# Attention with its normalisation moved behind the transfer to memory, and one transpose unit fewer

## The chip, the core and the metric

The kernel runs on one core of a Trainium2 chip. The core has a matrix engine (TensorE, PE in the profile, with its weight loads as PEld), VectorE (DVE), ScalarE (ACT), GpSimd (POOL) and SyncE (SP), which issues transfers; the engines run on their own and wait for each other through semaphores. The metric is the device time of one execution in microseconds, the median of several.

## What is computed

Three layers follow each other: attention with a threshold, a dense layer, and a mixture of experts with one expert per token.

```python
def _attn_ref(q, k, v, tau):                       # q, k, v: (4, 8, 576, 64)
    scores = matmul(q, k^T) / sqrt(64)
    thresh = max(scores, axis=-1) - tau            # tau = 0.02
    scores = where(scores >= thresh, scores, -1e9)
    attn = exp(scores - max(scores))
    attn = attn / (sum(attn) + 1e-9)
    return matmul(attn, v)

def _moe_ref(x, w_in, w_out):                      # x: (2304, 512), w_in: (512, 2048)
    h = x @ w_in
    return (h - tanh(h)) @ w_out

def _moe2_ref(x, ...):                             # 8 experts, 512 -> 1024 -> 512
    # each token: its best expert, scaled by a softmax weight and a sigmoid gate
```

## The kernel before

Everything is float32. Products that need accuracy split an operand into a rounded part (`hi`) and the rest (`lo`) and add three products, or stack the two parts of q on 128 partitions.

**Attention.** The 32 heads are 16 pairs; an iteration (`ITERS` = 8) works on two pairs, in nine groups (`GROUPS`). A group has two score tiles of 128 queries by 576 keys, `a` = 0 and 1, each in its own two banks of PSUM. The middle group (`g == NK`, NK = 4) holds the last 64 queries of both pairs, so its score tiles take twice the products. For each tile, VectorE takes the row maximum (L1021) and one small operation (L1026) that makes the threshold and the negated, scaled maximum; ScalarE computes the exponential with it (L891); VectorE masks and sums the row (L1032). TensorE transposes the result by products with an identity (L631, four per tile, and one for the 64 last keys of both tiles, L639), ScalarE copies the transposes to SBUF (L900, L903), and TensorE multiplies with v (L667). To normalise, VectorE adds EPS and takes the reciprocal (L1037, L1042), TensorE spreads the reciprocals over partitions by two products (L645; L642 in the middle group), and VectorE multiplies the output by them (L1054).

The stages run skewed: TensorE's program for group g is scores of tile 0, four transposes of group g-1, scores of tile 1, the products with v of group g-2, four transposes of group g-1, and the tail transpose with the `rinv` products. A score tile may be written when the mask has read its last use (`prob_ready`); transposes wait for the mask and for the copy of their bank. The order on each engine is written out by hand, and every engine works through its list in order.

GpSimd loads q and k of the next iteration (L384, L386) once the scores of that pair are done, subtracts to get the low parts of q (L395, four pieces over 64 partitions) and k (L402), and does the same for a piece of `w_in` (L430). Of the first pair, VectorE subtracts k and GpSimd q, before TensorE can begin. SyncE loads the raw copies, stores the finished pair (`x_t`, in DRAM) and so on, in one list.

**Dense layer.** Six blocks of 384 tokens, sixteen steps f each: twelve products give `h` (L718), ScalarE takes tanh (L925), VectorE subtracts (L1110) and splits, nine products with `w_out` follow two steps later (L726). x comes from DRAM twice, as raw values through SyncE and rounded through GpSimd's queue (`load_x`, L264), and GpSimd subtracts (`split_x`, L486). In the first block VectorE also splits a piece of `w_out` in each step, ahead of that step's g.

**Experts.** Gating, a table of tiles and eight experts follow; none of their steps changes.

## Time and profile before

| | |
|---|---|
| time, median of 3 runs | 1089.21 us (1087.46 to 1091.64) |
| the profiled execution | 1092.08 us, its span 1090.5 us |
| busy over the span | PE 1024.0, PEld 879.8, DVE 553.1, ACT 333.8, POOL 402.6 us |
| first score product, first product of the dense layer | 15.67 us, 329.92 us |
| one iteration, 152.56 to 190.73 us | PE 37.35, DVE 35.67, ACT 24.70, POOL 19.19 us busy |

The profiled execution is 2.9 us above the median. A product counts as busy until its modelled end, so the sum of PE says little on how close TensorE is to its limit; the starts of the weight loads (PEld), which run ahead of the products, tell better where it pauses. VectorE is over 90% busy in the first third of the span and 20 to 50% after it. "issue" as the reason of an idle time means that the profile shows nothing the engine waited for. A row of several instructions ("x4") is merged: its time runs from the first start to the last end.

### The profile page before, as it was taken

The numbers are of one execution on the slowest core, as the hardware profiler recorded it, in microseconds if no ns is written. First come the engines' busy times: TensorE is split into PE (matmuls) and PEld (weight loads), VectorE is DVE, ScalarE is ACT, GpSimd is POOL, SyncE is SP. The second block draws the span as 40 slices with busy tenths as digits, with TensorE's granted clock in tenths as the row PEclk, the third lists the DMA queues.
The fourth block names the chain that finished last, engine by engine and source line by source line (L and its number), as shares of the span: only waits on it lengthen the run. The fifth ranks groups of instructions, "written<-read, shape, count | busy, mean of one in ns | idle before, by whom it ended". The sixth has DMA issues, their size and how long they took to land.

```text
span 1090.5 us, 21877 instructions
## 1 busy us (share of the span) xinstructions
PE 1024.0 (94%) x6809; PEld 879.8 (81%) x6810; DVE 553.1 (51%) x1423; ACT 333.8 (31%) x621; POOL 402.6 (37%) x410
## 2 busy tenths in 40 slices
PE   3999999999999999999999999998399999999894
PEld 3788888888888989989898898997288888888783
DVE  3899999999985543434334434343323222232221
ACT  2666666666661111121111111212022222222120
POOL 5546354454622010120200301004576665757540
PEclk9999999999999999999999999999599999999998
DMA  7675656567425250030300300005698778787510
GB/s 220 188 239 150 204 177 208 163 200 222 147 51 147 68 145 1 21 67 1 87 0 0 87 0 29 1 1 200 204 412 308 250 240 275 247 263 241 192 69 19
DMA packets 60929, 156.53 MB, mean 144 GB/s; under 512 B 10590, under 2 KB 22878, under 8 KB 56800
## 3 DMA queue, kind: packets, MB, share of 16 engines
q1 hardware_dynamic: 34688, 74.51, 22.0%
q0 software_dynamic: 23184, 76.05, 21.6%
q10 hardware_dynamic: 3024, 5.53, 1.6%
q8 instruction: 21, 0.34, 0.1%
q14 instruction: 12, 0.10, 0.0%
HBM read 139.78 MB, written 17.59 MB: 144 GB/s over the span
## 4 chain that ended last, share of the span: by engine, by line
PE 75%; DVE 12%; DMA 5%; issue 3%; POOL 1%; POOLq 1%; ACT 0%; SPq 0%; DVEq 0%
PE psum L718 18%; PE psum L726 17%; PE psum L860 10%; PE psum L840 9%; PE psum L620 7%; PE psum L667 5%; DVE rowmax_sb L1021 4%; DVE prob L1032 4%; PE psum L631 4%; DMA w_sb<-w_experts 2%; PE psum L645 1%; PE psum L771 1%; PE psum L850 1%; DVE thr L1026 1%; DMA out<-y_out,y_tok 1%
## 5 line engine op out<-in xcount | busy, mean ns | idle before, releaser
L543 POOL TENSOR_TENSOR w_sb<-w_raw,w_sb 128x1024 f32 (+1 forms) x64 | 150.8, 2386 | 90.7 <-DMA w_sb<-w_experts 90.7
L1110 DVE TENSOR_TENSOR g<-psum,tanh 128x384 f32<-128x384 f32 x96 | 53.4, 557 | 231.3 <-ACT tanh L925 231.2
L891 ACT ACTIVATE prob<-psum,thr 128x576 f32<-128x576 f32 x144 | 106.8, 742 | 127.2 <-DVE thr L1026 127.2
L925 ACT ACTIVATE tanh<-psum 128x384 f32<-128x384 f32 x96 | 47.2, 492 | 292.4 <-PE psum L718 292.4
L718 PE MATMUL psum<-x_hi,win_hi 128*128 128x384 f32 x384 | 132.5, 345 | 1.3 <-DVE g L1110 1.3
L718 PE MATMUL psum<-x_hi,win_lo 128*128 128x384 f32 x384 | 129.2, 336 | 0.0
L718 PE MATMUL psum<-x_lo,win_hi 128*128 128x384 f32 x384 | 128.9, 336 | 0.0
L620 PE MATMUL psum<-klo,qst 128*128 128x288 f32 x320 | 104.8, 344 | 25.3 <-POOLq L462 15.7
L519 POOL DMA_INDIRECT routed<-rows,slot x18 | 19.2, 1066 | 294.4 <-DVE slot L1180 290.8
L840 PE MATMUL psum<-w_sb,xt_hi 128*128 x368 | 119.3, 405 | 2.8 <-DVE xt_lo L1256 2.3
L860 PE MATMUL psum<-w_sb,ht_hi 128*128 x368 | 116.6, 398 | 4.5 <-DVE ht_lo L1262 4.0
L1021 DVE TENSOR_REDUCE rowmax_sb<-psum 128x1 f32<-128x576 f32 x144 | 108.7, 755 | 23.7 <-PE psum L620 23.7
L1032 DVE SCALAR_TENSOR_TENSOR prob<-psum,thr,prob 128x576 f32<-128x576 f32 x144 | 116.5, 809 | 0.4
L726 PE MATMUL psum<-wout_hi,g_lo 128*128 128x512 f32 x288 | 114.0, 396 | 0.0
L726 PE MATMUL psum<-wout_lo,g_hi 128*128 128x512 f32 x288 | 113.6, 394 | 0.0
L726 PE MATMUL psum<-wout_hi,g_hi 128*128 128x512 f32 x288 | 112.6, 391 | 0.9 <-DVE g_lo L1115 0.6
L620 PEld LDWEIGHTS psum<-klo,qst 128*128 128x128 f32 x320 | 61.7, 193 | 40.1 <-DVE prob L1032 17.8
L631 PE MATMUL psum<-ident,prob 128*128 128x128 f32 x576 | 91.6, 282 | 0.3 <-ACT probt L900 0.3
L620 PE MATMUL psum<-khi,qst 128*128 128x288 f32 x320 | 90.9, 300 | 0.0
L840 PEld LDWEIGHTS psum<-w_sb,xt_hi 128*128 128x128 f32 x368 | 68.6, 191 | 18.7 <-issue 3.7
L860 PEld LDWEIGHTS psum<-w_sb,ht_hi 128*128 128x128 f32 x368 | 68.2, 190 | 18.5 <-issue 5.2
L667 PE MATMUL psum<-probt,vm 128*64 128x128 f32 (+1 forms) x1280 | 80.6, 269 | 0.5 <-ACT tailt L903 0.5
(149 smaller groups left out, 1806.5 us busy)
## 6 DMA issues: line engine op xcount, KB each, us to landing
w_raw<-w_experts SPq DMA_DIRECT2D x64, 512.0 KB, 4.8
w_sb<-w_experts POOLq DMA_DIRECT2D x32, 1024.0 KB, 9.4
raw<-qk SPq DMA_DIRECT2D x16, 640.0 KB, 5.1
khi<-qk POOLq DMA_DIRECT2D x16, 640.0 KB, 5.3
qst<-qk POOLq DMA_DIRECT2D x16, 576.0 KB, 4.4
xr<-routed ACTq DMA_DIRECT2D x21, 257.0 KB, 5.2
raw<-qk SPq DMA_DIRECT2D x16, 288.0 KB, 4.2
x_t<-xpair SPq DMA_DIRECT2D x16, 288.0 KB, 2.2
```

The lines of the kernel that those rows point to most:

```text
L543: pool.tensor_tensor(w_sb[:, columns(o + EW, CH)], raw_part[:, n * CH:n * CH + CH], w_sb[:, columns(o, CH)], ALU.subtract).then_inc(wlo_re ...
L620: last = pe.matmul(score[a][:, half, :], q_stationary(s, h, t), k[:, h, o:o + HALF], start=j == 0, stop=j == len(terms) - 1)
L631: last = pe.transpose(pt[a][:, k * P:k * P + P], prob[g % 3][:, o + k * P:o + k * P + P], ident[:, :])
L667: last = pe.matmul(ot[a * HD:a * HD + HD, out_at:out_at + width], st, mv, start=k == 0, stop=k == NK)
L718: last = pe.matmul(hps[f % 2], w[:, o:o + P], x[:, c, :], start=c == 0 and n == 0, stop=c == DC - 1 and n == 2)
L726: last = pe.matmul(yps[j], g[f % 4][:, t], w[:, f * D:f * D + D], start=f == 0 and n == 0, stop=f == FC - 1 and n == 2)
L840: last = pe.matmul(h3[b], x[:, c * P:c * P + P], w_sb[:, bass.ds(o + lo, BANK)], start=c == 0 and n == 0, stop=c == DC - 1 and n == 2)
L860: last = pe.matmul(y3, h[:, f * P:f * P + P], w_sb[:, bass.ds(o + lo, D)], start=f == 0 and n == 0, stop=f == EC - 1 and n == 2)
L891: act.activation(two(prob[g % 3][:, a * SEQ:a * SEQ + SEQ]), score[a], ACT.Exp, bias=thr[:, a, 1:2], scale=SCALE).then_inc(exp_ready, 1)
L1021: dve.tensor_reduce(rowmax_sb[:, a:a + 1], score[a], AX.XY, ALU.max).then_inc(max_ready, 1)
L1032: dve.scalar_tensor_tensor(tile, score[a], thr[:, a, 0:1], tile, ALU.is_ge, ALU.mult, accum_out=rowsum[:, a, 0:1]).then_inc(prob_ready, 1)
L1110: dve.tensor_tensor(g_sb[f % 2][:, :], hps[f % 2], tanh_sb[f % 2][:, :], ALU.subtract).then_inc(g_ready, 1)
```

## The change

The output of attention is left unnormalised when it is stored. Each mask leaves its row sum in a column of its own (`rowsum`, 18 columns an iteration). Once an iteration, VectorE adds EPS to the 18 columns, TensorE transposes them with one product behind the first score tile of group 2, VectorE takes the reciprocals (18x128), and SyncE stores them in DRAM (`inverse`). The dense layer loads x and, spread over 64 partitions a head, the reciprocals; VectorE multiplies them, ScalarE rounds, VectorE subtracts, in the steps f = 3 to 12 of the block before (`X_SCALE`, `X_HIGH`, `X_LOW`). For the first block GpSimd does it.

SCALE is multiplied into q: by GpSimd in place behind its subtraction, which is one instruction now; for the first pair by ScalarE, with VectorE's subtraction behind it. The exponential then needs only the negated maximum and no longer waits for the threshold. The threshold is a sum over two columns, -(-max + tau), by `tensor_reduce`; the second one stands behind the first mask. Transposes come in two units, of four (512 columns) and five (640); the second is ahead of the products with v. ScalarE copies two units instead of three and also the output (`copy_out`), from PSUM to `xpair`. Some small arrays of the expert table share the space of `yt`.

```diff
-            def normalise(it, g):
-...
-                    last = dve.tensor_tensor(xpair[s][:, t * P:t * P + P], ot[:, 0:P], tailt[r][:, P:2 * P], ALU.mult)
...
             def threshold(it, g, a):
                 dve.wait_ge(max_ready, TILES * it + 2 * g + a + 1)
-                dve.scalar_tensor_tensor(thr[:, a, :], cmul[:, :], rowmax_sb[:, a:a + 1], cadd[:, :], ALU.mult, ALU.add).then_inc(thr_ready, 1)
+                dve.tensor_reduce(thr[:, a:a + 1], negmax[:, a, :], AX.X, ALU.add, negate=True).then_inc(thr_ready, 1)

             def mask(it, g, a):
-                dve.wait_ge(exp_ready, TILES * it + 2 * g + a + 1)
+                n = TILES * it + 2 * g + a
+                dve.wait_ge(exp_ready, n + 1)
+                dve.wait_ge(thr_ready, n + 1)
                 tile = two(prob[g % 3][:, a * SEQ:a * SEQ + SEQ])
-                dve.scalar_tensor_tensor(tile, score[a], thr[:, a, 0:1], tile,
-                                         ALU.is_ge, ALU.mult, accum_out=rowsum[:, a, 0:1]).then_inc(prob_ready, 1)
+                dve.scalar_tensor_tensor(tile, score[a], thr[:, a:a + 1], tile,
+                                         ALU.is_ge, ALU.mult, accum_out=rowsum[:, columns(n, 1)]).then_inc(prob_ready, 1)
+
+            def add_eps(it):
+                dve.wait_ge(prob_ready, TILES * it + TILES)
+                dve.tensor_scalar(sum_eps[:, 0:TILES], rowsum[:, columns(TILES * it, TILES)], EPS, None, ALU.add).then_inc(eps_ready, 1)
+
+            def inverses(it):
+                wait(dve, rinv_stored, 64 * it)
+                dve.reciprocal(rinv[0:TILES, :], turned_sums[0:TILES, :]).then_inc(rinv_ready, 1)
...
             def exponentials(it, g, a):
                 n = TILES * it + 2 * g + a
-                act.wait_ge(thr_ready, n + 1)
+                act.wait_ge(max_ready, n + 1)
...
                 act.activation(two(prob[g % 3][:, a * SEQ:a * SEQ + SEQ]), score[a], ACT.Exp,
-                               bias=thr[:, a, 1:2], scale=SCALE).then_inc(exp_ready, 1)
+                               bias=negmax[:, a, 0:1]).then_inc(exp_ready, 1)
...
             def group(it, g, start):
...
                 scores(it, g, 1)
+                if g >= 1 or not start:
+                    transposes(*before(it, g, 1), 1)
                 if g >= 2 or not start:
                     times_v(*before(it, g, 2))
-                if g >= 1 or not start:
-                    transposes(*before(it, g, 1), 1)
-                if g >= 1 or not start:
-                    transposes_tail(*before(it, g, 1))
...
             def split_q(it, s):
-                for a in range(2):
-                    for o in (0, HALF):
-...
+                pool.tensor_tensor(q_low, raw[s][HD:P, 0:2 * SEQ].rearrange("p (a n) -> p a n", a=2), q_low, ALU.subtract).then_inc(qlow_ready, 1)
+                pool.wait_ge(step_const, PHASE1_CONST)
+                pool.wait_ge(qlow_ready, 2 * it + s)
+                q = qst[s][:, :].rearrange("p (a n) -> p a n", a=2)[:, :, 0:SEQ]
+                pool.tensor_scalar(q, q, SCALE, None, ALU.mult).then_inc(qklo_ready[s], 1)
...
+            act.activation(first_q, first_q, ACT.Copy, scale=SCALE).then_inc(q_scaled, 1)
...
+            dve.scalar_tensor_tensor(first_low, raw[0][HD:P, 0:2 * SEQ].rearrange("p (a n) -> p a n", a=2), SCALE, first_low,
+                                     ALU.mult, ALU.subtract).then_inc(qklo_ready[0], 1)
...
                     sp.dma_start(x_pairs[2 * it + s], xpair[s][:, :]).then_inc(x_stored[s], 16)
-
+                sp.wait_ge(rinv_ready, it + 1)
+                for s in range(2):
+                    o = s * 2 * (NK + 1)
+                    sp.dma_start(inverses[2 * it + s][:, 0:NK * P].rearrange("a (g n) -> g a n", n=P), rinv[o:o + 2 * NK, :]).then_inc(rinv_stored, 16)
+                    sp.dma_start(inverses[2 * it + s][:, NK * P:SEQ], rinv[2 * NK + s:2 * NK + s + 1, :].rearrange("p (a n) -> p a n", a=2)).then_inc(rinv_stored, 16)
...
+            def x_scale(k, s, c, loaded):
+                dve.wait_ge(x_loaded[s], 16 * X_PARTS * loaded)
+                dve.wait_ge(x_split, DC * k + c - 1)
+                dve.tensor_tensor(x_sb[c % 2][:, :], x_lo[s].bitcast(f32)[:, c, :], x_hi[s].bitcast(f32)[:, c, :], ALU.mult).then_inc(x_scaled, 1)
```

TensorE, the end of a group in the first iteration, from the last score product of tile 1 to the next group's first score product. `tailt` and `probt` are transposed tiles in SBUF. Before, then after:

```order
L620 MATMUL psum<-khi,qst 128x288
L667 MATMUL psum<-probt,vm 64x128 [waits norm_ready,copied]
L667 MATMUL psum<-probt,vm 64x128 x7
L667 MATMUL psum<-tailt,vt 64x128 x2
L631 MATMUL psum<-ident,prob 128x128 [waits copied,prob_ready]
L631 MATMUL psum<-ident,prob 128x128 x3
L639 MATMUL psum<-ident,prob 128x128 [waits copied,rinv_ready]
L645 MATMUL psum<-ident,rinv 64x128 x2
L620 MATMUL psum<-klo,qst 128x288 [waits prob_ready]
```

```order
L630 MATMUL psum<-khi,qst 128x288
L644 MATMUL psum<-ident,prob 128x128 [waits copied,prob_ready]
L644 MATMUL psum<-ident,prob 128x128 x4
L663 MATMUL psum<-probt,vm 64x128 [waits out_copied,copied]
L663 MATMUL psum<-probt,vm 64x128 x7
L663 MATMUL psum<-probt,vt 64x128 x2
L630 MATMUL psum<-klo,qst 128x288 [waits prob_ready]
```

The five transposes stand together ahead of the products with v, and the `rinv` products are gone.

VectorE, one group inside the loop over iterations; "ISA" and "REGISTER_ALU" are register instructions. Before, then after:

```order
L1021 TENSOR_REDUCE rowmax_sb<-psum 128x1 [waits scores_ready]
L1037 TENSOR_REDUCE rowsum_eps<-rowsum 128x2 [waits prob_ready]
L1026 SCALAR_TENSOR_TENSOR thr<-cmul,rowmax_sb,cadd 128x2 [waits max_ready]
L1040 ISA
L229 REGISTER_ALU [waits eps_ready]
L1042 RECIPROCAL rinv<-rowsum_eps 128x2 [waits transposed]
L1020 REGISTER_ALU
L1021 TENSOR_REDUCE rowmax_sb<-psum 128x1 [waits scores_ready]
L1026 SCALAR_TENSOR_TENSOR thr<-cmul,rowmax_sb,cadd 128x2 [waits max_ready]
L1032 SCALAR_TENSOR_TENSOR prob,rowsum<-psum,thr,prob 128x576 [waits exp_ready]
L1054 TENSOR_TENSOR xpair<-psum,tailt 128x128 [waits pv_ready]
L1032 SCALAR_TENSOR_TENSOR prob,rowsum<-psum,thr,prob 128x576 [waits exp_ready]
```

```order
L1046 TENSOR_REDUCE negmax<-psum 128x1 [waits scores_ready]
L1054 TENSOR_REDUCE thr<-negmax 128x1 [waits max_ready]
L1045 REGISTER_ALU
L1046 TENSOR_REDUCE negmax<-psum 128x1 [waits scores_ready]
L1062 ISA [waits thr_ready,exp_ready]
L1062 SCALAR_TENSOR_TENSOR prob,rowsum<-psum,thr,prob 128x576
L1054 TENSOR_REDUCE thr<-negmax 128x1 [waits max_ready]
L1062 ISA [waits thr_ready,exp_ready]
L1062 SCALAR_TENSOR_TENSOR prob,rowsum<-psum,thr,prob 128x576
```

Three vector instructions are gone, the second threshold is behind the first mask, and each mask's wait sits on a register instruction in front of it.

## Rows read from the trace of the kernel before

**Rows 1.** Timeline, TensorE's weight loads, one group: start us, us, work, [idle before <-releaser]
```profile
172.33 0.19 PEld L620 LDWEIGHTS psum<-klo,qst 128*128 128x128 f32 x1 [0.17 <-issue]
...
172.84 0.49 PEld L631 LDWEIGHTS psum<-ident,prob 128*128 128x128 f32 x4
173.29 0.19 PEld L620 LDWEIGHTS psum<-klo,qst 128*128 128x128 f32 x1
...
174.02 0.85 PEld L667 LDWEIGHTS psum<-probt,vm 128*64 128x64 f32 x16 [0.17 <-issue]
...
175.26 0.42 PEld L631 LDWEIGHTS psum<-ident,prob 128*128 128x128 f32 x4 [0.17 <-issue]
175.65 0.14 PEld L639 LDWEIGHTS psum<-ident,prob 128*128 128x128 f32 x1
175.96 0.20 PEld L645 LDWEIGHTS psum<-ident,rinv 128*64 128x64 f32 x4 [0.17 <-issue]
176.33 0.19 PEld L620 LDWEIGHTS psum<-klo,qst 128*128 128x128 f32 x1 [0.17 <-issue]
```

**Rows 2.** Timeline of VectorE in the same group
```profile
173.16 0.76 DVE L1021 TENSOR_REDUCE rowmax_sb<-psum 128x1 f32<-128x576 f32 x1 [0.22 <-PE psum L620]
...
173.96 0.22 DVE L1026 SCALAR_TENSOR_TENSOR thr<-cmul,rowmax_sb,cadd 128x2 f32<-128x2 f32 x1
...
174.27 0.76 DVE L1021 TENSOR_REDUCE rowmax_sb<-psum 128x1 f32<-128x576 f32 x1
175.06 0.22 DVE L1026 SCALAR_TENSOR_TENSOR thr<-cmul,rowmax_sb,cadd 128x2 f32<-128x2 f32 x1
175.20 0.81 DVE L1032 SCALAR_TENSOR_TENSOR prob<-psum,thr,prob 128x576 f32<-128x576 f32 x1
...
176.14 0.81 DVE L1032 SCALAR_TENSOR_TENSOR prob<-psum,thr,prob 128x576 f32<-128x576 f32 x1
...
177.16 0.76 DVE L1021 TENSOR_REDUCE rowmax_sb<-psum 128x1 f32<-128x576 f32 x1 [0.21 <-PE psum L620]
```

**Rows 3.** Timeline of ScalarE in the same group
```profile
174.31 0.74 ACT L891 ACTIVATE prob<-psum,thr 128x576 f32<-128x576 f32 x1 [1.01 <-DVE thr L1026]
175.32 0.74 ACT L891 ACTIVATE prob<-psum,thr 128x576 f32<-128x576 f32 x1 [0.27 <-DVE thr L1026]
175.96 1.08 ACT L900 ACTIVATE probt<-psum 128x512 f32<-128x512 f32 x2
```

**Rows 4.** Timeline of GpSimd, one iteration; last row: group by line (busy us, mean ns)
```profile
152.56 0.73 POOL L384 DMA_DIRECT2D qst<-qk  x1 [4.81 <-PE psum L620]
...
158.75 3.08 POOL L395 TENSOR_TENSOR qst<-raw,qst 64x288 fp32r<-64x288 f32 x4 [4.91 <-DMA khi<-qk]
161.92 3.34 POOL L402 TENSOR_TENSOR klo<-raw,khi 128x320 fp32r<-128x320 f32 x4
...
190.73 0.73 POOL L384 DMA_DIRECT2D qst<-qk  x1 [4.81 <-PE psum L620]
...
L436 POOL MEMSET pad_rows<- 128x514 f32 x1 | 0.6, 559 | 0.0
```

**Rows 5.** Timeline of VectorE while GpSimd subtracts
```profile
179.06 0.68 DVE L1026 SCALAR_TENSOR_TENSOR thr<-cmul,rowmax_sb,cadd 128x2 f32<-128x2 f32 x1
...
182.04 0.15 DVE L1037 TENSOR_REDUCE rowsum_eps<-rowsum 128x2 f32<-128x4 f32 x1
```

**Rows 6.** Timeline of the start, VectorE and TensorE
```profile
10.84 1.49 DVE L1083 TENSOR_TENSOR klo<-raw,khi 128x1280 fp32r<-128x1280 f32 x1 [10.84 <-DMA khi<-qk]
...
15.67 0.61 PE L620 MATMUL psum<-klo,qst 128*128 128x288 f32 x1 [15.67 <-POOLq L462]
```

**Rows 7.** Timeline at the start of the dense layers, SyncE's issues and TensorE
```profile
330.76 1.55 SPq L322 DMA_DIRECT2D rows<-w_out  x2
...
335.64 0.44 PE L718 MATMUL psum<-x_hi,win_hi 128*128 128x384 f32 x1 [1.28 <-DVE g L1110]
```

**Rows 8.** Groups by line, whole span: count | busy us, mean ns | idle before, releaser
```profile
L1110 DVE TENSOR_TENSOR g<-psum,tanh 128x384 f32<-128x384 f32 x96 | 53.4, 557 | 231.3 <-ACT tanh L925 231.2
```

More of the change, by code:

```diff
@@ L105, in build @@
         table = sb("table", [1, 256], i32)
+        x_sb = [sb(f"x_sb{n}", [P, TB]) for n in range(2)]
         both = whole.enter_context(ExitStack())
@@ L188, in build @@
         score = [psum[:, 2 * a:2 * a + 2, 0:HALF] for a in range(2)]
-        pt = [psum[:, 4 + a, :] for a in range(2)]
-        tl, ot = psum[:, 6, :], psum[:, 7, :]
+        pt_all, ot = psum[:, 4:7, :].rearrange("p b n -> p (b n)"), psum[:, 7, :]
+        UNIT = (slice(0, NK * P), slice(NK * P, 2 * SEQ))
+        turned_sums = psum[:, 0, BANK - P:BANK]
+        assert HALF <= BANK - P and SCALE == 2.0 ** -3
         hps = [psum[:, b, 0:TB] for b in range(2)]
@@ L286, in _ @@
             load_qk(0, 0)
-            sp.dma_start(tau_sb[:, :], tau.to_broadcast([P, 1])).then_inc(tau_loaded, 16)
+            for a in range(2):
+                sp.dma_start(negmax[:, a, 1:2], tau.to_broadcast([P, 1])).then_inc(tau_loaded, 16)
             sp.wait_ge(qkhi_loaded[0], 32)
@@ L909, in group @@
                     copies(*before(it, g, 1))
+                if g >= 2 or not start:
+                    copy_out(*before(it, g, 2))
+            act.wait_ge(qkhi_loaded[0], 32)
+            first_q = qst[0][:, :].rearrange("p (a n) -> p a n", a=2)[:, :, 0:SEQ]
+            act.activation(first_q, first_q, ACT.Copy, scale=SCALE).then_inc(q_scaled, 1)
             for g in range(GROUPS):
@@ L950, in gate_exponentials, with x_high, tokens_block @@
                 act.activation(zexp[:, :], zsum[:, :], ACT.Exp, scale=-1.0).then_inc(zexp_ready, 1)
[L952 removed]
+            def x_high(k, s, c):
+                act.wait_ge(x_scaled, DC * k + c + 1)
+                act.activation(x_hi[s][:, c, :], x_sb[c % 2][:, :], ACT.Copy).then_inc(xhi_ready, 1)
+            def tokens_block(k, s, start, more=True):
                 for f in range(FC):
                     tanh(k, f)
+                    if more and f in X_HIGH:
+                        x_high(k + 1, 1 - s, X_HIGH.index(f))
                     if not start:
@@ L1067, in group @@
+            def inverses(it):
+                wait(dve, rinv_stored, 64 * it)
+                dve.reciprocal(rinv[0:TILES, :], turned_sums[0:TILES, :]).then_inc(rinv_ready, 1)
+            def group(it, g, start):
+                if g == 1 and not start:
+                    add_eps(it - 1)
+                if (g, 0) == SUMS_AT and not start:
+                    dve.wait_ge(scores_ready, scores_seen(it, g, 0))
+                    inverses(it - 1)
                 row_max(it, g, 0)
-                if old:
-                    sum_eps(*before(it, g, 1))
@@ L1070, in group @@
                 threshold(it, g, 0)
-                if old:
-                    inverse(*before(it, g, 1))
                 row_max(it, g, 1)
+                mask(it, g, 0)
                 threshold(it, g, 1)
-                mask(it, g, 0)
-                if g >= 2 or not start:
-                    normalise(*before(it, g, 2))
                 mask(it, g, 1)
```

254 lines of the change are left out of this document (122 added, 132 removed).

## Prediction

> **What bounds the kernel now.** I read the busy shares over time first (TensorE full throughout, VectorE full in the first third only), then the order of work inside one attention group on each engine, then what ends each engine's idle time. The change touches the attention stage and the handover to the dense layers; the experts are left alone.
>
> One group of the attention stage lasts 4.00 us. [rows 1] are the weight loads of TensorE in such a group: first score tile (172.33), four transposes (172.84), second score tile (173.29), the products with v (174.02), four transposes (175.26), the tail transpose (175.65), the two products that spread `rinv` (175.96), and the next group's first score tile at 176.33. The reader is to see that the loads follow each other without a pause except in four places, and that there it is always 0.17 us "issue": into and out of the 128*64 form. VectorE is next to full in the same group [rows 2]: from row maximum to row maximum 173.16 to 177.16, with 0.21 us idle. ScalarE waits for `thr` before both exponentials [rows 3]. So TensorE sets the pace here, with VectorE 0.2 us behind: taking work from one of them alone gives nearly nothing, and the change takes work from both.
>
> **TensorE, step by step.** Dropped per group: the `rinv` products and the two form changes around them. From the tail transpose to the next score tile is 176.33-175.65 = 0.68 us, of which the transpose's own load, 0.14, stays as the fifth of the second unit. The products with v move behind that unit; the number of form changes falls from four to two. 4.00-0.68+0.14 = 3.46 us [rows 1]. From above: 3.55, if the transposes behind the second score tile keep the pitch of the first four, (173.29-172.84)/4 = 0.11 each, and the tail its 0.14. From below: 3.4, since the unit no longer begins behind a form change.
>
> Is the 0.17 us really tied to the form? At 175.96 the `rinv` product waits for no semaphore of its own in the order of instructions and still has the gap, and the two starts of [rows 1] that do wait for semaphores but keep the form (172.84, 173.29) have none. The Trainium skill says the same in TensorEngine Tiling (Array Packing), Key Properties: changing the tiling mode drains TensorE. By this rule the two gaps vanish with the two changes (3.46); if the gaps belonged to the waits they would stay, 3.46+0.34 = 3.8, and the kernel would come out 72x0.34 = 24 us later than I forecast. The rows speak for the first.
>
> **VectorE.** Dropped per group: the sum with EPS, the reciprocal, the normalising product. From [rows 2]: row maximum to dependent threshold 0.79 (174.27 to 175.06), threshold 0.14 (to 175.20), mask 0.94-0.21 for the normalising product behind it = 0.73, second mask to next maximum 1.02-0.21 idle = 0.81. New order: 0.79+0.14, 0.79, 0.73, 0.14, 0.81 = 3.40 us. The masks now wait on an extra register instruction in the loop, because their sums go to a column whose place is computed. What such a wait costs is in [rows 3]: the exponential at 174.31, which has one, starts 0.13 after its threshold ended (173.96+0.22), the one at 175.32 starts 0.04 after (175.06+0.22). So 0.09 each, at most 0.18: VectorE 3.40 to 3.58.
>
> The second loop that must close: score tile to maximum 0.83 (172.33 to 173.16), maximum and threshold 0.93, second maximum 0.79, mask with its sum 0.81, then the next score tile may overwrite: 3.36, with one register wait 3.45. The exponential starts right after the maximum instead of after the threshold and lasts 0.74 [rows 3]; it is done before the second maximum is, so the first mask follows that at once. The second threshold behind the first mask delays the second mask by 0.14, already in the sum.
>
> The threshold itself was `scalar_tensor_tensor` with two SBUF inputs and is now a `tensor_reduce` with one. [rows 5] show the difference while GpSimd works: 0.68 us at 179.06 for the former (0.22 otherwise), 0.15 at 182.04 for a `tensor_reduce` of the same size. The GPSIMD Engine Reference of the Trainium skill (Specifications) gives the reason: the SBUF interface is shared, and VectorE instructions with two SBUF inputs suffer. If every small VectorE instruction were stretched, two thresholds in some four groups of nine would cost 4x2x0.5 = 4 us an iteration, 32 us in all; the row at 182.04 says no.
>
> **ScalarE.** It gains the copy of the output, 128 columns. Exponential to next start 0.64 (175.32 to 175.96), the copies 1.08 for 1024 columns: 1152 columns 1.22, the output under 0.54. 2x0.64+1.22+0.54 = 3.04 us, below 3.5: hidden as long as the pace is above 3.1 [rows 3].
>
> **GpSimd.** The q part is now one subtraction and a multiplication by SCALE over 128x1152. The four subtractions took 3.08 us; the multiplication is bounded by a fill of 514 columns (0.56, so 1.25 for 1152) and by that 3.08 [rows 4]. I take 1.5, since one input is nearer to the fill. Its cover: keys and queries of pair 0 are asked for at 152.56 and complete at 165.26 (161.92+3.34), and the score tile that needs them starts at 172.33: 7.1 us of slack. With groups 0.5 us shorter the window loses about 3 us and the chain gains 1.5: some 2.5 us of cover are left. GpSimd's loop over an iteration also grows: two pairs of 12.70 us, and four subtractions for the weights like the four at 158.75, about 3.1, are 28.5 now; with the multiplications, and some 0.4 a pair saved by the merged subtraction, 30.7, under the 33.2 that follow.
>
> **One iteration** (nine groups) took 190.73-152.56 = 38.17 us [rows 4]: 36.0 at the pace, 1.0 for the eight extra score products of the middle group (four take 0.51, [rows 1]), and 1.1 where VectorE was late, as at 179.06. New: 9x3.5 + 1.0 + 0.2 for the transpose and reciprocal of the collected sums = 32.7; I let half of the 1.1 stay: 33.2. Saved 5.0 us, eight times 40 us.
>
> **Start.** The first score tile waits until 15.67, for GpSimd's split of q. The data are there at 10.84 [rows 6]. Now ScalarE scales (1152 columns, 1.2), in parallel with VectorE's 1.49 for `klo`, then VectorE's 1152 columns, 1.35: 10.84+1.49+1.35+0.1 = 13.8. Saved 1.9; between 1.0, if the loads of pair 1, now issued earlier, delay `khi`, and 2.2.
>
> **Handover.** SP now issues four stores of the reciprocals ahead of the first two `wout` loads, and six x loads instead of two ahead of the third. An issue there takes 1.55/2 = 0.78, small ones perhaps half [rows 7]: 1.6 to 3.1 us before VectorE can split `wout`, and behind that split is `g`, for which TensorE already idles 1.28 us at 335.64. That adds to the stall; the third load, late too, can cost another 0 to 2. I take 3 us lost (1.5 to 5), and 0.6 gained at the last groups, whose tail has no `rinv` step.
>
> **Dense layers.** Scaling and splitting x moves to VectorE and ScalarE: eight products of the size of `g` per block, 8x0.56 = 4.5 us on an engine that waits 231 us for `tanh` over 96 steps, 2.4 us before each [rows 8]. Nothing, as long as x has landed by the fourth step.
>
> **Sum.** -40 -1.9 -0.6 +3 = -39.5 us. The profiled execution took 1092.1 us (span 1090.5), 2.9 over the median 1089.2: 1052.6 for it, 1050 for the median.
>
> **Rivals.**
> - VectorE and the register waits set the pace, or the gaps of TensorE stay: 3.7 to 3.9 us a group. For it: every loop above ends within 0.2 us of the others, and waits that meet late add up. Against: TensorE alone did 4.00 with the same neighbours. Each 0.1 us is 72x0.1 = 7 us: 1065 to 1079, at the middle 1072.
> - All loops meet at the low ends, 3.4 us, and none of the 1.1 stays: 72x0.1 + 4 = 11 us less, 1039.
> - Nothing comes of it: TensorE still waits in each group for a mask that is as late as before, because the score tile needs its buffer back. [rows 2] speak against it, since three VectorE steps ahead of that mask or behind it are gone. 1087.
> - Slower: GpSimd's multiplication becomes the bound. Its loop of 28.5 us gains two multiplications less 0.8. From 5.2 us a multiplication on, the loop is as long as an iteration is today; at 7 us it is 41.7, eight times 3.5 us more: 1089+28-2 = about 1115. The rows allow 3.1 at most, unless rewriting its own input in place costs more than any row shows.
>
> **How the numbers follow.** Forecast 0.66; slower pace 0.20; low ends 0.07; nothing 0.03; GpSimd 0.04. The range reaches from 1037 (low ends) to 1070, which is the middle of the slower pace; about 0.17 stay outside. A measurement of this kernel can tell 0.5%, 5.4 us, from no change: faster 0.93, same 0.03, slower 0.04.
>
> **What would show it.** After the change a steady group should read about 3.5 us between first score tiles, with two 0.17 us gaps instead of four; thresholds near 0.15 us also beside GpSimd; the first score tile at 13.8; loads of pair 0 about 33 us apart; a stall of 3 to 5 us before `g` at the start of the dense layers. I am wrong if TensorE shows waits for masks in every group, if the score tile of a new pair waits for GpSimd, or if the scaling in the dense layers makes TensorE wait.

## The result, and the profile after

The changed kernel takes 1115.9 us (median of 4 runs, 1113.5 to 1117.4), the kernel before 1090.4 beside it: a ratio of 1.024 with a 95% interval of 1.021 to 1.027. Forecast were 1050 and a range of 1037 to 1070. The change makes the kernel slower, and what bounds its attention stage is GpSimd's loop, to which the prediction gave 0.04.

The span grew from 1090.5 to 1113.5 us. By the first product of the dense layers (329.9 before, 343.0 after) 13.1 us of the 23.0 have been lost; the dense layers take 9.3 us more, the experts 0.6. Against the forecast the first dense product is 55.6 us late (343.0 for 287.4, which is 329.9 - 40 - 1.9 - 0.6), so most of the error lies in attention.

What was meant to get faster did. TensorE's weight loads in a group that nothing disturbs (after; columns as in [rows 1]):

```profile
241.64 0.19 PEld L630 LDWEIGHTS psum<-klo,qst 128*128 128x128 f32 x1 [0.17 <-DVE prob L1062]
...
242.15 0.49 PEld L644 LDWEIGHTS psum<-ident,prob 128*128 128x128 f32 x4
242.61 0.19 PEld L630 LDWEIGHTS psum<-klo,qst 128*128 128x128 f32 x1
...
243.12 0.60 PEld L644 LDWEIGHTS psum<-ident,prob 128*128 128x128 f32 x5
243.89 0.85 PEld L663 LDWEIGHTS psum<-probt,vm 128*64 128x64 f32 x16 [0.17 <-issue]
...
245.13 0.19 PEld L630 LDWEIGHTS psum<-klo,qst 128*128 128x128 f32 x1 [0.17 <-DVE prob L1062]
```

From 241.64 to 245.13 are 3.49 us, where [rows 1] show 4.00; two gaps of 0.17 are left of four. VectorE's thresholds take 0.15, as forecast; each second mask in the loop waits 0.20 for its threshold, and once an iteration the reciprocal of the collected sums takes 0.94:

```profile
229.84 0.94 DVE L1073 RECIPROCAL rinv<-psum 18x128 f32<-18x128 f32 x1
...
241.37 0.15 DVE L1054 TENSOR_REDUCE thr<-negmax 128x1 f32<-128x2 f32 x1
241.72 0.82 DVE L1062 SCALAR_TENSOR_TENSOR prob<-psum,thr,prob 128x576 f32<-128x576 f32 x1 [0.20 <-DVE thr L1054]
```

The loss is in GpSimd. Its timeline over one iteration after, beside [rows 4]:

```profile
199.65 0.78 POOL L410 DMA_DIRECT2D qst<-qk  x1
200.43 0.56 POOL L412 DMA_DIRECT2D khi<-qk  x1
209.94 2.64 POOL L419 TENSOR_TENSOR qst<-raw,qst 64x1152 fp32r<-64x1152 f32 x1 [8.95 <-DMA khi<-qk]
212.75 3.12 POOL L423 TENSOR_SCALAR qst<-qst 128x1152 fp32r<-128x1152 f32 x1 [0.17 <-POOL qst L419]
215.86 3.29 POOL L429 TENSOR_TENSOR klo<-raw,khi 128x320 fp32r<-128x320 f32 x4
219.11 0.60 POOL L447 DMA_DIRECT2D win_hi<-w_in  x1
219.70 0.54 POOL L447 DMA_DIRECT2D wout_hi<-w_out  x1
220.23 0.73 POOL L410 DMA_DIRECT2D qst<-qk  x1
...
229.21 2.65 POOL L419 TENSOR_TENSOR qst<-raw,qst 64x1152 fp32r<-64x1152 f32 x1 [7.70 <-DMA khi<-qk]
232.03 3.12 POOL L423 TENSOR_SCALAR qst<-qst 128x1152 fp32r<-128x1152 f32 x1 [0.18 <-POOL qst L419]
...
241.20 0.78 POOL L410 DMA_DIRECT2D qst<-qk  x1
```

Three things are to be seen. The multiplication (L423) takes 3.12 us, the upper end of its bounds, not 1.5. The load of a pair follows the work ahead of it at once: the 4.81 us for which GpSimd waited for TensorE in [rows 4] are gone, so that its loop sets the period. And the wait for the keys is 8.95 and 7.70 us, where [rows 4] have 4.91. The loads of the first pair stand 41.1 us apart on the mean (35.52 to 281.88, six iterations) against 38.4 before (37.20 to 267.44). The second pair of the iteration in [rows 4], in the same timeline of the kernel before, had waits of 4.45 and 4.65:

```profile
170.74 0.71 POOL L384 DMA_DIRECT2D qst<-qk  x1 [4.45 <-PE psum L620]
...
176.64 3.08 POOL L395 TENSOR_TENSOR qst<-raw,qst 64x288 fp32r<-64x288 f32 x4 [4.65 <-DMA khi<-qk]
```

The totals of GpSimd's waits in the attention stage (us in total, times, longest) of the kernel before:

```profile
POOL qst L395 <- DMA khi<-qk: 71.5, 14, 7.5
POOL qst L384 <- PE psum L620: 56.5, 13, 4.9
```

and of the one after, where the wait for TensorE has no line any more:

```profile
POOL qst L419 <- DMA khi<-qk: 113.7, 14, 10.2
```

SyncE's timeline after shows what the load at 241.20 meets. It issues the raw q and k of both pairs, and two loads of w_in, behind the store of the last pair, the four new stores of reciprocals, and GpSimd's subtractions, which free the buffers. The first of these stores goes out at 231.68, and the loads begin 4.8 us behind the store of x_t (230.98), where it was 1.0 us before: the change moves SyncE's loads back as well as GpSimd's forward.

```profile
231.68 0.75 SPq L332 DMA_DIRECT2D inverse<-rinv  x1
...
235.78 0.58 SPq L293 DMA_DIRECT2D raw<-qk  x1
236.56 0.43 SPq L294 DMA_DIRECT2D raw<-qk  x1
240.03 0.33 SPq L302 DMA_DIRECT2D win_raw<-w_in  x1
240.58 0.54 SPq L293 DMA_DIRECT2D raw<-qk  x1
241.31 0.44 SPq L294 DMA_DIRECT2D raw<-qk  x1
241.93 0.33 SPq L302 DMA_DIRECT2D win_raw<-w_in  x1
```

Before, the last of them went out at 186.54 and GpSimd's load followed at 190.73 [rows 4]:

```profile
186.54 0.33 SPq L284 DMA_DIRECT2D win_raw<-w_in  x1
```

In each iteration but the first, all six go out within 6 us of the first pair's load after, and three before, all ahead of it; its waits are 7.9 to 10.2 us after and 4.6 to 5.3 before. No load of SyncE's falls so near to the second pair's, which waits 6.2 to 7.7 us after and 4.65 to 5.2 before; ahead of it, in GpSimd's own queue, stand the two loads of the weights, and they now go out directly before it (219.11, 219.70, 220.23).

TensorE then stands still for the first pair of each iteration, seven times 4.1 to 6.8 us and 37.9 in all by the waits for klo: one of the signs by which the prediction said it would be wrong. Its weight loads at one of these places, after ("issue" in this row; the products behind it are shown as waiting for klo, which was done at 219.15, 215.86 + 3.29):

```profile
219.39 0.29 PEld L630 LDWEIGHTS psum<-klo,qst 128*128 128x128 f32 x1 [4.66 <-issue]
```

Its clock falls with it. Three stretches around that stall, after (length, busy time of PE, PEld, DVE, ACT and POOL with their instructions, granted clock, DMA share, GB/s); 1.00 is 2.4 GHz, and 0.71 a mixture of 2.4 and 1.2:

```profile
209.00:215.00 6.00, 5.97 (x68) 5.22 (x66) 5.48 (x15) 4.46 (x9) 4.89 (x2) 1.00 0.33 106
215.00:222.00 7.00, 2.61 (x11) 2.60 (x12) 1.74 (x4) 1.37 (x4) 6.51 (x9) 0.71 0.23 57
222.00:231.00 9.00, 9.00 (x83) 8.13 (x81) 7.02 (x17) 5.21 (x10) 1.79 (x1) 0.85 0.73 237
```

**Two theories.** A: GpSimd's serial work is the bound, so every microsecond on it is one of the time, and taking the multiplication off gives the forecast. B: it is the landing of the loads; once GpSimd no longer waits for TensorE its loads fall on SyncE's, and the longer waits do more than the multiplication.

### The profile page after: what moved, and what is told of

Read it like the earlier page. It is cut to its first block, busy times and chain, and to the rows that moved or that the text cites. A ratio compares the mean times of both kernels' runs of the same rounds, so it can differ in the third digit from the quotient of the medians.

```text
span 1113.5 us, 21252 instructions
## 1 busy us (share of the span) xinstructions
PE 1004.2 (90%) x6545; PEld 882.1 (79%) x6546; DVE 524.2 (47%) x1240; ACT 345.6 (31%) x650; POOL 412.7 (37%) x348
## 4 chain that ended last, share of the span: by engine, by line
PE 43%; DMA 22%; POOL 14%; issue 13%; POOLq 3%; DVE 3%; ACT 1%; SPq 0%; DVEq 0%; ACTq 0%
PE psum L715 18%; PE psum L723 17%; DMA khi<-qk 11%; DMA w_sb<-w_experts 10%; POOL klo L429 4%; POOL qst L419 3%; POOL w_sb L553 3%; PE psum L630 2%; POOLq L580 2%; PE psum L857 2%; PE psum L768 1%; POOL win_lo L456 1%; PE psum L663 1%; PE psum L644 1%; PE psum L760 1%
## 5 line engine op out<-in xcount | busy, mean ns | idle before, releaser
L630 PE MATMUL psum<-klo,qst 128*128 128x288 f32 x320 | 109.8, 358 | 59.7 <-POOL klo L429 37.9
L888 ACT ACTIVATE prob<-psum,negmax 128x576 f32<-128x576 f32 x144 | 106.9, 742 | 129.3 <-DVE negmax L1046 82.0
L1046 DVE TENSOR_REDUCE negmax<-psum 128x1 f32<-128x576 f32 x144 | 108.5, 753 | 65.3 <-PE psum L630 63.8
L1062 DVE SCALAR_TENSOR_TENSOR prob<-psum,thr,prob 128x576 f32<-128x576 f32 x144 | 117.6, 817 | 13.8 <-DVE thr L1054 12.6
L630 PEld LDWEIGHTS psum<-klo,qst 128*128 128x128 f32 x320 | 64.9, 203 | 73.1 <-issue 55.2
L644 PE MATMUL psum<-ident,prob 128*128 128x128 f32 x648 | 102.1, 288 | 0.4 <-ACT probt L897 0.4
L630 PE MATMUL psum<-khi,qst 128*128 128x288 f32 x320 | 95.2, 312 | 0.0
L419 POOL TENSOR_TENSOR qst<-raw,qst 64x1152 fp32r<-64x1152 f32 x15 | 39.8, 2650 | 125.4 <-DMA khi<-qk 113.7
L644 PEld LDWEIGHTS psum<-ident,prob 128*128 128x128 f32 x648 | 84.6, 150 | 1.1 <-DVE prob L1062 0.8
L897 ACT ACTIVATE probt<-psum 128x512 f32<-128x512 f32 (+1 forms) x144 | 85.4, 648 | 0.2
```

The lines of the kernel that those rows point to most:

```text
L419: pool.tensor_tensor(q_low, raw[s][HD:P, 0:2 * SEQ].rearrange("p (a n) -> p a n", a=2), q_low, ALU.subtract).then_inc(qlow_ready, 1)
L630: last = pe.matmul(score[a][:, half, :], q_stationary(s, h, t), k[:, h, o:o + HALF], start=j == 0, stop=j == len(terms) - 1)
L644: last = pe.transpose(pt_all[:, at:at + P], prob[g % 3][:, o:o + P], ident[:, :])
L888: act.activation(two(prob[g % 3][:, a * SEQ:a * SEQ + SEQ]), score[a], ACT.Exp, bias=negmax[:, a, 0:1]).then_inc(exp_ready, 1)
L897: act.activation(probt[g % 3][:, UNIT[u]], pt_all[:, UNIT[u]], ACT.Copy).then_inc(copied, 1)
L1046: dve.tensor_reduce(negmax[:, a, 0:1], score[a], AX.XY, ALU.max, negate=True).then_inc(max_ready, 1)
```

## The experiments

Each was run beside the kernel before on the same chip; the ratios are to those runs, with 95% intervals.

**e1: ScalarE multiplies.** GpSimd's `tensor_scalar` goes; a semaphore of its own now tells that klo is ready.

```diff
-                pool.tensor_scalar(q, q, SCALE, None, ALU.mult).then_inc(qklo_ready[s], 1)
...
+            def scale_q(it, s, a):                     # ScalarE
+                act.wait_ge(qlow_ready, 2 * it + s)
+                q = qst[s][:, a * KW:a * KW + SEQ]
+                done = act.activation(q, q, ACT.Copy, scale=SCALE)
...
+            SCALE_AT = {2: (0, 1, 0), 3: (0, 1, 1), 6: (1, 0, 0), 7: (1, 0, 1)}
```

> The changed kernel, but the multiplication of the queries by SCALE is taken off GpSimd and done by ScalarE, in place, in two halves of 576 columns a pair at the ends of groups 2, 3 (second pair) and 6, 7 (first pair of the next iteration). GpSimd's loop was 41.1 us an iteration in the profile after. Theory A (GpSimd's serial loop is the bound, and its denser loads make each other late): without two multiplications of 3.12 us, and with the DMA waits back at about 5 us instead of 7.7 to 9, the loop is 28 to 30 us, TensorE sets the pace again with groups of 3.5 us, 33 us an iteration: 8 x 8 = 64 us less, 1050 to 1058; ScalarE has 0.5 us a group to spare for halves of about 0.65 us. Theory B (the landing of the loads stays at 8 us whatever GpSimd does): 41.1 - 6.2 = 34.9 us, 50 us less, about 1066, and GpSimd still without a pause. If the multiplication was not the cause: 1115.

1074.4 us, ratio 0.987 (0.983 to 0.992): 41 us under the change, but between the theories' 1050 to 1058 and 1115, and above B's 1066. An iteration reads 35.6 us. The multiplication costs most of what was lost, but the waits have not shrunk (110.1 us for the 14 loads), and they now hold ScalarE, whose half of the first pair waits for GpSimd's subtraction in group 7. GpSimd's timeline in e1:

```profile
213.09 0.73 POOL L410 DMA_DIRECT2D qst<-qk  x1 [0.96 <-PE psum L628]
...
222.88 2.66 POOL L419 TENSOR_TENSOR qst<-raw,qst 64x1152 fp32r<-64x1152 f32 x1 [8.51 <-DMA khi<-qk]
```

and ScalarE's, in a group 7:

```profile
190.05 0.69 ACT L916 ACTIVATE qst<-qst 128x576 fp32r<-128x576 f32 x1 [1.72 <-POOL qst L419]
```

Without any multiplication on GpSimd its wait for TensorE is only 0.96 us ahead of this load, and the wait for the keys is still 8.5. So A alone is not enough.

**e2: klo made twice.** The four subtractions of `split_k` run twice.

```diff
-                for a in range(2):
+                for n in range(2):
+                  if n == 1:
+                    pool.wait_ge(k_once, 2 * it + s)
+                  for a in range(2):
...
```

> The changed kernel with more work for GpSimd: it makes klo twice (the four subtractions of a pair, 3.3 us, are done again with the same result). Theory A (GpSimd's loop has no slack at all): every microsecond of it is one of the time, 6.6 us an iteration, seven of them and one pair at the start: 1116 + 46 to 53 = 1160 to 1170. If GpSimd still had slack, or if the loads and not GpSimd's work set the pace: under 1125.

1166.8 us, ratio 1.071 (1.066 to 1.077); 51 us over the change. GpSimd's loop is the bound of the changed kernel, with no slack.

**e3: the weights' loads behind the second pair's.**

```diff
-                split_qk(it, 0)
-                load_w_hi(it)
-                split_qk(it, 1)
+                split_qk(it, 0)
+                split_qk(it, 1, load_w_hi)        # called between its loads and its subtractions
...
```

> The changed kernel with the two loads of the weights (w_hi) issued by GpSimd behind the loads of the second pair instead of ahead of them. The work is the same, the two issues (0.60 + 0.54 us) move into the wait for the pair's loads. If the weights in the same queue make the second pair's keys late (7.7 us of wait against about 5 in the kernel before): 7 x (2.7 + 1.1) = 27 us less, about 1090. If they do not: only the issues, 7 x 1.1 = 8 us less, about 1108.

1102.7 us, ratio 1.014 (1.009 to 1.018): 13 us under the change, between the two. The waits fall from 113.7 to 90.6 us in all, in part because the issues (1.14 us) now lie inside them; in the iteration from 199 us the second pair waits 3.84 us, the first still 8.56 and 9.02. The weights in the same queue explain the second pair's delay, not the first's, and 4.3 us of the gain are given back in new waits ahead of the loads (2.5 for TensorE, 1.8 "issue").

**e4: SyncE's loads spread.** Only the order on SyncE changes:

```diff
+            def spread(it, start):
+                if not start:
+                    taken_v(it - 1, 1, True)       # v and the store of x, second pair
+                sp.wait_ge(qklo_ready[0], 2 * it + 2)
+                load_qk(0, 2 * it + 2)
+                if not start:
+                    store_inverses(it - 1)
+                sp.wait_ge(qklo_ready[1], 2 * it + 2)
+                load_qk(1, 2 * it + 3)
+                taken_v(it, 0, True)
+                for s in range(2):
+                    sp.wait_ge(winlo_ready, 2 * it + s + 1)
+                    load_win(s, 2 * it + 2 + s)
...
```

> The changed kernel with SyncE's loads in another order: those of raw q and k go out in groups 1 to 3 and those of raw w_in behind the store of the first pair in group 6, instead of all six together just as GpSimd asks for the next first pair. GpSimd's work is untouched. Theory B (the loads land late because they meet SyncE's): the first pair's wait falls from 8.9 to about 5 us, the second pair's 7.7 us (behind the weights in its own queue) stays; 7 x 4 = 28 us less, about 1088. If a load's landing does not depend on SyncE's loads: 1116.

1086.0 us, ratio 0.999 (0.997 to 1.001), 30 us under the change with GpSimd's work untouched. The waits are 81.6 us in all:

```profile
219.98 0.78 POOL L424 DMA_DIRECT2D qst<-qk  x1
...
226.16 2.64 POOL L433 TENSOR_TENSOR qst<-raw,qst 64x1152 fp32r<-64x1152 f32 x1 [4.84 <-DMA khi<-qk]
```

and, of the second pair before it:

```profile
208.03 2.63 POOL L433 TENSOR_TENSOR qst<-raw,qst 64x1152 fp32r<-64x1152 f32 x1 [6.88 <-DMA khi<-qk]
```

The first pairs wait 4.6 to 4.9 us, as in [rows 4]; at most two of SyncE's loads are left within 6 us of the first pair's load. The second pairs still wait 6.1 to 7.4, behind the weights, as expected. B's mechanism is there: the landing of a load depends on which other loads it meets.

**e6: both.** e1 and e4 together.

> Both at once: ScalarE multiplies by SCALE, and SyncE's loads are spread. With ScalarE alone (e1) group 7 of every iteration took 5.0 us instead of 3.5, since ScalarE's half of the first pair waited there for GpSimd's subtraction, and that for the first pair's keys (8.5 us of wait). If the collision with SyncE's loads makes that wait: it is about 5 us, the subtraction is done before ScalarE comes to it, groups 6 and 7 read 3.5 to 3.7 us, 8 x 1.4 = 11 us less than e1: 1063. If not: 1074 as e1.

1060.0 us, ratio 0.976 (0.973 to 0.979). GpSimd waits for TensorE again (24.0 us in 12 times), and keys are there in 5.11, or 5.75 on the mean:

```profile
202.97 0.73 POOL L424 DMA_DIRECT2D qst<-qk  x1 [2.26 <-PE psum L642]
...
209.36 2.65 POOL L433 TENSOR_TENSOR qst<-raw,qst 64x1152 fp32r<-64x1152 f32 x1 [5.11 <-DMA khi<-qk]
```

Groups 6 and 7 read 3.5 us. The four kernels side by side, medians in us:

| | loads together | loads spread |
| --- | --- | --- |
| GpSimd multiplies | 1115.9 (the change) | 1086.0 (e4) |
| ScalarE multiplies | 1074.4 (e1) | 1060.0 (e6) |

They come from three series of runs; by the ratios to the kernel before of each series, 1.024, 0.999, 0.987 and 0.976, taking the multiplication off is worth 39 us, the spread 27, both 52. The two upper kernels also lose some 6 us in the dense layers at a gap that the lower two don't have (told below), and this is no part of GpSimd's loop. At the first dense product, ahead of that gap, the profiles read 343.0, 312.1, 306.0 and 292.8: 37 and 31 us alone, 50 together. Each edit is worth less beside the other, and both theories hold a part.

**e5 and e12: the same in the kernel before.** e5 makes klo twice in the kernel before, with the edit of e2; e12 adds the spread of e4 to that.

> The kernel before with GpSimd making klo twice, 3.3 us a pair, about what the multiplication costs the changed kernel. Theory A: the loop of the kernel before has 38.2 - 28.9 = 9.3 us an iteration to spare, so 6.6 more are hidden: 1086 to 1096. If more work on GpSimd costs time of its own (by making its loads collide, or by slowing VectorE's instructions at the shared interface), the kernel before gets slower too: over 1105.

> e5 (the kernel before, klo made twice: 1115 us) with SyncE's loads spread as in e4. If e5 lost its 27 us because GpSimd's loads fell on SyncE's once GpSimd had no pause, then the spread gives the slack back: GpSimd's loop is 28.9 + 6.7 + 2 = 37.6 us at 5 to 6 us of wait a pair, just under the 38.2 of the kernel before: 1088 to 1096. If the extra work itself cost the time: 1115.

e5: 1115.2 us, ratio 1.024 (1.020 to 1.029). So 6.7 us of work on an engine that idled 9.3 us an iteration are not hidden. e12: 1096.8 us, ratio 1.005 (1.003 to 1.007): with the loads spread they nearly are, and the time is just above the 1088 to 1096 expected. A pair's load on GpSimd's timeline in e5, and the wait for it:

```profile
207.22 0.74 POOL L385 DMA_DIRECT2D qst<-qk  x1
...
217.72 3.08 POOL L396 TENSOR_TENSOR qst<-raw,qst 64x288 fp32r<-64x288 f32 x4 [9.21 <-DMA khi<-qk]
```

and in e12, where GpSimd waits for TensorE again:

```profile
194.06 0.73 POOL L393 DMA_DIRECT2D qst<-qk  x1 [0.72 <-PE psum L632]
200.01 3.10 POOL L404 TENSOR_TENSOR qst<-raw,qst 64x288 fp32r<-64x288 f32 x4 [4.66 <-DMA khi<-qk]
```

This is the clearest pair of the study: the same work, 18 us apart (21 by the ratios), by the moment at which loads go out. Nothing of the change is in either. The spread without the extra work was not run in the kernel before, so what it is worth there by itself is not shown.

**e8, e7, e9: the handover.** e8 is the change with the first two `wout` loads ahead of the last stores.

```diff
+                    if not more and s == 1:
+                        first_wout()      # the waits, then wout_raw[0] and [1]; taken from behind the stores
                     sp.wait_ge(out_copied, done)
```

> The changed kernel with one edit: the first two loads of wout go out ahead of the last store of x and the four stores of reciprocals (3.3 us of issues on SyncE). If those stores make the stall at the start of the dense layers, it falls from 3.4 to about 0.5 us and the clock of the 20 us behind it rises from 0.91 to about 1.0: 3 to 5 us less, 1111 to 1113. If the load itself sets it: 1116.

1113.3 us, ratio 1.025 (1.022 to 1.028), not distinguishable from the change. The time is close to the 1111 to 1113 expected if the stores make the stall, but the stall was not gone, only moved: from 7.9 us into the dense layers (3.39 us at 350.89) to 16.8 us into them. TensorE's timeline after, and then in e8:

```profile
350.89 0.62 PE L715 MATMUL psum<-x_hi,win_hi 128*128 128x384 f32 x1 [3.39 <-DVE g L1123]
```

```profile
353.94 0.45 PE L719 MATMUL psum<-x_hi,win_hi 128*128 128x384 f32 x1 [3.52 <-DVE g L1127]
```

The third load of `wout` stands behind the six x loads of the next block. e7 is e6 with that edit, and with the reciprocal taken ahead of the transpose:

```diff
+                dve.reciprocal(sum_eps[:, 0:TILES], sum_eps[:, 0:TILES]).then_inc(eps_ready, 1)
-                dve.reciprocal(rinv[0:TILES, :], turned_sums[0:TILES, :]).then_inc(rinv_ready, 1)
+                dve.tensor_copy(rinv[0:TILES, :], turned_sums[0:TILES, :]).then_inc(rinv_ready, 1)
```

> e6 with two more edits: the reciprocal is taken of 128x18 sums ahead of the transpose instead of 18x128 behind it (the 0.94 us row becomes a copy of about 0.2), and the first two loads of wout go out ahead of the last store of x and the four stores of reciprocals. The group with the sums falls from 4.4 to about 3.7: 8 x 0.7 = 5.6 us. The stall of 3.4 to 3.5 us ahead of g at the start of the dense layers falls to under 1, and the lower clock behind it, some 1.5 us, goes: 4 us. In all 10 us under e6, about 1053. If the reciprocal's time lies beside TensorE's work after all: 1058.

1058.7 us, ratio 0.974 (0.971 to 0.977), the same as e6 within the intervals. The group with the sums fell from 4.38 to 3.77 us, but the one ahead of it grew from 3.64 to 3.89, by the reciprocal that is now there; the handover's stall (3.35 us) stands 17 us into the dense layers, as in e8. e9 takes the x loads of the second block behind the third and fourth `wout` loads:

```diff
+                if f == 4:                # in the loop over f from 2; the waits for the stores come here too
...
+                    load_x(sp, 1)
...
-        X_SCALE, X_HIGH, X_LOW = (3, 5, 7, 11), (3, 5, 7, 11), (4, 6, 9, 12)
+        X_SCALE, X_HIGH, X_LOW = (5, 7, 9, 11), (5, 7, 9, 11), (6, 8, 10, 12)
```

> e7 with the handover mended further. In e8 and e7 the stall of 3.4 us was not gone but 17 us later: the third load of wout waited behind the six x loads of the second block. Here the third and fourth loads go out ahead of those x loads, and the second block's x is scaled in steps 5, 7, 9, 11 instead of 3, 5, 7, 11. If the order on SyncE makes the stall: none over 1 us is left in the first 40 us of the dense layers, and the clock there is about 1.0: 4 to 5 us under e7 (1058.7), 1054. If x is then late for its own steps: a new stall at steps 5 to 7, and 1058 as before.

1053.4 us, ratio 0.965 (0.963 to 0.967). TensorE has no wait over 0.5 us left in the first 100 us of the dense layers, and its clock is whole. The first 20 us of them, columns as in the stretches above, after:

```profile
343.00:363.00 20.00, 16.61 (x81) 15.50 (x80) 7.72 (x16) 2.25 (x5) 1.41 (x6) 0.91 0.63 161
```

and in e9:

```profile
290.00:310.00 20.00, 19.95 (x108) 18.20 (x104) 10.85 (x21) 3.07 (x7) 1.61 (x6) 1.00 0.69 186
```

With e8 this bears out that the order of SyncE's list makes the stall. This is the fastest version, 3.5% under the kernel before.

**e10: four form changes.** e7 with the last transpose of the second unit between the key tiles of the products with v.

```diff
                     for k in range(NK + 1):
+                        if between is not None and k == 2 and s == (0 if g <= NK else 1):
+                            between()                # the transpose that unit 1 now leaves out
                         for a in range(2):
...
```

> e7 with the same products in another order on TensorE: the last transpose of the second unit stands between the second and the third key tile of the products with v, so that the weights' form changes four times in a group instead of twice. The prediction put 0.17 us to each change. If the gap belongs to the change: two more in each of 72 groups, 0.34 us, the group reads 3.83 instead of 3.49, 72 x 0.34 = 24 us over e7, 1083. If the gaps belong to waits: 1059.

1073.1 us, ratio 0.984 (0.982 to 0.986): 14 us over e7 by the times and 11 by the ratios (they ran beside different runs of the kernel before), not 24. TensorE's weight loads:

```profile
191.74 0.41 PEld L682 LDWEIGHTS psum<-probt,vm 128*64 128x64 f32 x8 [0.17 <-issue]
192.33 0.14 PEld L662 LDWEIGHTS psum<-ident,prob 128*128 128x128 f32 x1 [0.17 <-issue]
192.59 0.42 PEld L682 LDWEIGHTS psum<-probt,vm 128*64 128x64 f32 x8
...
193.39 0.19 PEld L643 LDWEIGHTS psum<-klo,qst 128*128 128x128 f32 x1 [0.17 <-issue]
```

The gap comes with the form, where the program has no wait; the fourth (192.33 + 0.14 to 192.59) is 0.12. A free group reads 3.80 instead of 3.49. Of nine groups the middle one (4.91) did not change and the three around the sums changed by -0.1 to 0.2: the price is 1.7 us an iteration, not 9 x 0.34 = 3.1.

**e11: the second threshold ahead of the first mask,** one line moved back in e7.

```diff
-                mask(it, g, 0)
                 threshold(it, g, 1)
+                mask(it, g, 0)
```

> e7 with one part of the change undone: the second threshold ahead of the first mask. By the prediction's second loop (3.45 us from a score tile to the next in its buffer) the first mask comes 0.15 us later, 3.6 us, over the 3.49 of TensorE: 0.1 us in each of 72 groups, 7 us over e7, 1066. If that loop has more slack: 1059. The second mask's wait for its threshold, 0.20 us in e7, should be gone.

1064.7 us, ratio 0.976 (0.973 to 0.978). It is 6 us over e7 by the times, and 1.6 by the ratios, since e7 and e11 ran beside different runs of the kernel before (1087.6 and 1090.6); the times alone don't settle it. TensorE's weight loads in e11 do:

```profile
219.51 0.19 PEld L643 LDWEIGHTS psum<-klo,qst 128*128 128x128 f32 x1 [0.34 <-DVE prob L1091]
...
223.16 0.19 PEld L643 LDWEIGHTS psum<-klo,qst 128*128 128x128 f32 x1 [0.34 <-DVE prob L1091]
```

Groups of 3.65 us, and TensorE waits 0.34 for the first mask in nearly every one, where e7 has 0.17 and 3.49: the mask loop of the prediction, forecast at 3.6. GpSimd's loads of the first pair, which wait for TensorE in both, stand 34.52 us apart, 33.72 in e7: eight times 0.8 are 6.4 us, near the 7 expected. The second mask's wait for its threshold is gone, as expected.

## Why the prediction was wrong, point by point

**The step that failed** is the paragraph on GpSimd: "28.5 now; with the multiplications, and some 0.4 a pair saved by the merged subtraction, 30.7, under the 33.2 that follow", and with it the 2.5 us of cover for the first pair and the rival's threshold of 5.2 us. The loop measured 41.1. Two things in it were wrong, and they differ in weight.

- *The size of the multiplication.* Taken at 1.5 us "since one input is nearer to the fill", it measured 3.12, the same in 15 of 15 within 0.03, also at 49.16, where VectorE is busy for 0.53 of the 3.12 us. The prediction's own upper bound was 3.1. The Trainium skill, GPSIMD Engine Reference (Engine selection), calls one input "roughly line-rate". Here a multiplication of 1152 columns took longer than the subtraction of two inputs over as many (2.64, on 64 partitions). Where a page and a row differ, the row holds. Put into the prediction's own sum this is 28.5 + 2x3.12 - 0.8 = 33.9 us, against 33.2: 0.7 an iteration, some 6 us, and still a forecast of 1056.
- *The waits for the loads, taken as constants.* The 28.5 us contain twice 4.91 us of waiting for keys. In the iteration shown they measured 8.95 and 7.70, 6.8 us more: 33.9 + 6.8 = 40.7. The sum had also left out the two issues of the weights' loads (0.60 and 0.54) and put 3.1 for their subtraction, which took 2.75 (238.45 to 241.20): 41.5, as this iteration reads (199.65 to 241.20). Of what the sum missed, the waits are the larger part: 6.8 us, against 3.2 for two multiplications of 3.12 instead of 1.5. The waits for TensorE (4.81 and 4.45 us) were read as slack that work may fill. They were also the distance that kept GpSimd's loads behind SyncE's and behind the weights. With the first microseconds filled the loads move up to the others, land later, and fill the rest by themselves. e5 and e12 show it without the change, e4 and e6 with it; e3 shows the part of the weights. Where on their way the loads meet is not shown. The Trainium skill states the ground for it in DMA: Bandwidth & Descriptors (Issuing engines are not separate DMA queues): transfers of all issuing engines run interleaved on the same 16 DMA engines. The trace agrees as far as it shows landings: medians of 7.2 and 8.2 us for loads that took 4.4 and 5.3 before; the interleaving itself is in no row. The prediction counted the queues that loads pass, and not the loads that they meet.

A multiplication of 1.5 us would most likely not have saved the forecast. With the waits as measured the loop would be 41.1 - 3.2 = 37.9 us, above 33.2, and in e1, with no multiplication on GpSimd at all and the loads together, the time was 1074, though there ScalarE's wait for the subtraction is a part of it. That run was not made.

The rival to which 0.04 was given named the right engine, and its 1115 us are met by luck: it took 7 us for a multiplication and left the waits as they were, and the 7.8 us too many for two multiplications are about what the waits grew by.

**What held.** TensorE's 3.46 to 3.55 us a group: 3.49 (by its own pitch, 0.45 for the four transposes where [rows 1] have 0.39, the upper bound is 3.52). The tie of the 0.17 us to the form: shown again in e10. VectorE's thresholds, 0.15 beside GpSimd. The mask loop, 3.45 forecast and under 3.49, and 3.6 with the other order: 3.65 in e11. ScalarE was not the bound in the change (in e1 it waits, for GpSimd), and scaling x in the dense layers cost nothing: they take 418.2 us in e9 from the first to the last product of `x_hi` with `win_hi`, 419.5 before. With GpSimd relieved (e6) the first dense product starts at 292.8, where 287.4 had been forecast. The start: the first score tile at 14.7 (15.08 in e6) instead of 13.8, since the keys landed at 11.7 instead of 10.84 [rows 6]; that is the saving of 1.0 that the prediction gave for loads of pair 1 that delay `khi`. The handover, "3 us lost (1.5 to 5)": the stall is 3.39 us where [rows 7] have 1.28, 2.1 more, and the clock, 0.91 over 20 us, costs another 1.8, which the sum had no term for; 3.9 in all, and e8 and e9 bear out the order of loads that it was worked out from.

**What was mis-sized beside it.** The reciprocal, within "0.2 for the transpose and reciprocal": 0.94 us of VectorE, and the group with it 4.38 instead of 3.5, some 0.7 us an iteration more than put down, 5.6 in all. With the 1.3 us of the start in e6 that is 6.9, where e6 misses the forecast of the first dense product by 5.4; one of its early iterations was shorter than the others (32.2 us, 34.53 to 66.69, and 34.1 later).

**What stays open.** A gap of 4.0 us stands in the dense layers after, with nothing that TensorE waited for:

```profile
562.91 0.68 PE L715 MATMUL psum<-x_hi,win_hi 128*128 128x384 f32 x1 [3.98 <-issue]
```

With 0.98 of clock in the 100 us from 563 on it costs some 6 us, and so more of the 9.3 us of the dense layers than the handover. It stands some 220 us into them in the change and in e2, e3, e4 and e8, the five kernels in which GpSimd multiplies, and not in the others. What makes it was not tried.

## What to carry to other kernels

A wait of an engine for another can be counted as slack for work that moves none of its transfers; if the engine also issues loads, fill the wait in thought and look which loads of other queues then go out in the same microseconds. When a loop has a transfer in it, give its landing a range from the trace's own spread (here waits of 4.6 to 7.5 us before) and not its usual value. And a serial engine that issues, waits and computes in one loop should be relieved before a faster neighbour shortens its period: here the order of SyncE's loads was worth nearly as much as the arithmetic, 31 us beside 37 at the first dense product.

## What the runs showed of the hardware

- Landing of 576 and 640 KB on GpSimd's queue in the attention stage: medians 4.4 and 5.3 us before, 7.2 and 8.2 after, 5.1 and 5.9 in e4, which changes only the order on SyncE.
- GpSimd multiplies 128x1152 by a number in 3.12 us, and subtracts 64x1152 in 2.64 in one instruction where four took 3.08 [rows 4].
- The reciprocal of 2304 values took VectorE 0.94 us as 18x128, read from PSUM, and 0.27 as 128x18 (e7); a copy of 18x128 from PSUM took 0.28 (e7), so the time went by the columns of the reciprocal and not by PSUM.
- A stall of TensorE of 4.4 us came with a lower granted clock: 0.71 in the 7 us around it, 0.85 in the next 9.
